# Attention in 32-query score tiles with one exponential per branch, and weight slabs split in place

## The diff under test

The attention is written anew; the feed-forward block and the experts stay as they are.

- Local scores: tiles of 32 queries of both heads (64 rows: the queries of a head stand against zeros in the other head's 64 rows), 41 keys each. Two such tiles share the 128 rows; 9 tiles lie side by side in one bank, 18 products per pair, after one product that writes the mask for all.
- Pooled scores: 3 products of 96 rows (48 queries of two heads interleaved in blocks), 144 keys.
- Each branch has one maximum, one subtraction (VectorE, PSUM to SBUF), one exponential (ScalarE, without the sum), one sum and one reciprocal (VectorE) per pair, and a normalisation on GpSimd (two instructions for the local branch).
- Value products of the local branch: 18 per pair, each 70 keys x 64 columns of v against 64 queries.
- q and k are loaded and transposed for two pairs at a time (128 rows), 192 positions of both pairs in a round; q and k take turns from pair to pair.
- The order of the pairs goes batch by batch, so that the first tile of the feed-forward block is complete after the first 4 pairs, and it is split before the attention ends.
- The weight slabs are loaded into the place of their low part and split there; ScalarE writes the high part (before: VectorE).

```diff
-    QT, NT = 96, 6
-    KSTEP, KW = 93, 111
+    SUB, LW = 32, 41
+    LT, KWIN = S // (2 * SUB), 70
+    OFF = (0, 29)
+    QB, NQB = 96, 2 * SD // 96
+    KD = SD // 2
+    GRP = 4
...
         @block.gpsimd
+            def normalise_local(p):
+                pool.wait_ge(loc_recip, p + 1)
+                wait(pool, probT, 4 * p - 4)
+                for e in range(2):
+                    if e:
+                        pool.wait_ge(vsum, p + 1)
+                        wait(pool, w_lo, min(p - SLAB_LO + 1, NWA))
+                    pr = slice(e * 2 * SUB, (e + 1) * 2 * SUB)
+                    last = pool.tensor_tensor(
+                        pwin[pr, p % 2, :, OFF[e]:OFF[e] + LW], ploc[pr, :, 0:LW],
+                        lrec[pr, p % 2, :].unsqueeze(2).to_broadcast([2 * SUB, LT, LW]), ALU.mult)
+                last.then_inc(loc_normed, 1)
+            def normalise_pooled(p):
+                pool.wait_ge(pool_recip, p + 1)
+                pool.wait_ge(loc_normed, p + 1)
+                pool.tensor_tensor(ppool[:, :, 0:SD], ppool[:, :, 0:SD],
+                                   prec[:, p % 2, :].unsqueeze(2).to_broadcast([QB, NQB, SD]), ALU.mult
+                                   ).then_inc(pool_normed, 1)
+            def period(p):
+                sum_v(p)
+                if 0 <= p - SLAB_LO < NWA:
+                    split_lo(p - SLAB_LO, raw_part(p - SLAB_LO, 0), raw_part(p - SLAB_LO, 1))
+                normalise_local(p)
+                normalise_pooled(p)
...
         @block.scalar
-            def exps(a):
-                for n in range(2 * nt):
-                    o = a.s2 * 2 * BANK + (n // 2) * stride + (n % 2) * w
-                    last = act.activation(prob[0:np_, a.s6, n * w:(n + 1) * w], ps[0:np_, o:o + w], ACT.Exp, scale=sc,
-                                          bias=nmax[0:np_, a.s6, n:n + 1], accum_out=ssum[0:np_, a.s6, n:n + 1])
+            def exp_local(p):
+                act.wait_ge(loc_shifted, p + 1)
+                act.activation(ploc[:, :, 0:LW], ploc[:, :, 0:LW], ACT.Exp, scale=SCALE).then_inc(loc_exped, 1)
+            def copy_probT(p, n, rows, cols):
+                act.wait_ge(probT, 4 * p + n + 1)
+                wait(act, pv, 3 * p - 1 + n if n < 2 else 3 * p + 1)
+                act.copy(pT[0:rows, n % 2, 0:cols], ps[0:rows, (PT_BANK + n % 2) * BANK:(PT_BANK + n % 2) * BANK + cols]
+                         ).then_inc(probT_out, 1)
+            def period(p):
+                t = turning(p) if p < NPAIR else None
+                if p:
+                    copy_probT(p - 1, 0, KD, NY0)
+                    copy_probT(p - 1, 1, KD, NY1)
+                if t:
+                    turned_copy(*t, 0, TURN_BANK)
+                if p < NPAIR:
+                    exp_local(p)
+                if t:
+                    turned_copy(*t, 1, TURN_BANK)
+                if p:
+                    copy_od(p - 1)
+                    copy_probT(p - 1, 2, KWIN, GRP * P)
+                if t:
+                    turned_copy(*t, 2, TURN_BANK)
+                if p:
+                    copy_probT(p - 1, 3, KWIN, GRP * P)
+                if p < NPAIR:
+                    exp_pooled(p)
+                if 0 <= p - SLAB_HI < NWA:
+                    split_hi(p - SLAB_HI, raw_part(p - SLAB_HI, 0), raw_part(p - SLAB_HI, 1))
...
         @block.vector
-                dve.tensor_scalar(sm, sm, 1e-9, None, ALU.add).then_inc(summed_eps, 1)
+            def shift_local(p):
+                dve.wait_ge(loc_maxed, p + 1)
+                wait(dve, loc_normed, p)
+                dve.tensor_tensor(ploc[:, :, 0:LW], local_scores(),
+                                  lmax[:, p % 2, :].unsqueeze(2).to_broadcast([P, LT, LW]), ALU.subtract
+                                  ).then_inc(loc_shifted, 1)
+            def sum_local(p):
+                dve.wait_ge(loc_exped, p + 1)
+                dve.tensor_reduce(lsum[:, p % 2, :], ploc[:, :, :], AXX, ALU.add).then_inc(loc_summed, 1)
...
         @block.tensor
+            def local_scores(p):
+                g, s = p // 2, p % 2
+                for n in range(2):
+                    pe.wait_ge(turned_out[n], 3 * g + 3)
+                wait(pe, loc_shifted, p)
+                pe.matmul(bank(0, LT * LW), spread[:, :], mask[:, :, :].rearrange("p t n -> p (t n)"),
+                          start=True, stop=True)
+                for t in range(LT):
+                    for e in range(2):
+                        k0 = win(t) + OFF[e]
+                        last = pe.matmul(ps[e * 2 * SUB:(e + 1) * 2 * SUB, t * LW:(t + 1) * LW],
+                                         qz[:, g % 2, s, 2 * t + e, :, :].rearrange("p h i -> p (h i)"), kT[:, g % 2, s, k0:k0 + LW],
+                                         start=False, stop=True, skip_group_check=True)
+                last.then_inc(loc_scored, 1)
+            def local_values(p, t, b, c, n, cols):
+                probs = pT[0:KWIN, n, cols:cols + P].rearrange("p (e h i) -> p e h i", e=2, h=2)
                 for h in range(2):
+                    last = pe.matmul(bank(b)[h * D:(h + 1) * D, c:c + 2 * SUB].rearrange("p (e i) -> p e i", e=2),
+                                     vwin[:, p % 2, t, h, :], probs[:, :, h, :], start=True, stop=True)
+                return last
+            def period(p):
+                t = turning(p) if p < NPAIR else None
+                if p < NPAIR:
+                    local_scores(p)
+                if p:
+                    turn_pooled(p - 1, 0)
+                    turn_pooled(p - 1, 1)
+                if t:
+                    next_turn(*t, 0)
+                if p < NPAIR:
+                    pooled_scores(p)
+                if t:
+                    next_turn(*t, 1)
+                if p:
+                    times_v_pooled(p - 1)
+                    turn_local(p - 1, 0)
+                if t:
+                    next_turn(*t, 2)
+                if p:
+                    turn_local(p - 1, 1)
+                    times_v_local(p - 1, 0)
+                    times_v_local(p - 1, 1)
...
+            pe.wait_ge(loc_shifted, NPAIR)
+            ffn_in(0, 0)
+            pe.wait_ge(pool_shifted, NPAIR)
+            ffn_in(0, 1)
+            period(NPAIR)
```

More of the change, by code:

```diff
@@ L229, in build @@
[L229 to L260, removed]
@@ L426, in load_slab @@
[L426 to L456, removed]
+            def load_raw(g, is_k):
+                raw, src = (kraw, k) if is_k else (qraw, q)
+                wait(sp, turned, 6 * g - 6 + 3 * is_k + 3 if g else 0)
+                for s in range(2):
+                    for h in range(2):
+                        sp.dma_start(raw[s * D:(s + 1) * D, :, :, h, :].rearrange("p c r d -> p (c r) d"),
+                                     rows_of(src, g, s, h)).then_inc(raw_in[is_k], 16)
@@ new lines, in load_slab @@
+            def load_slab(j, dst_in, dst_out, s):
+                sp.dma_start(dst_in.rearrange("p (kk n) -> p kk n", kk=NK), win_v[:, :, ds(j * P, P)]).then_inc(s, 16)
+                sp.dma_start(dst_out, w_out[ds(j * P, P), :]).then_inc(s, 16)
+            load_raw(0, 0)
+            load_raw(0, 1)
+            load_pooled(0)
+            load_windows(0)
+            load_small()
+            load_raw(1, 0)
+            load_raw(1, 1)
+            for p in range(NPAIR):
+                if p:
+                    load_windows(p)
+                if p + 1 < NPAIR:
+                    load_pooled(p + 1)
+                if p < NWA:
+                    wait(sp, w_hi, p - 1)
+                    load_slab(p, raw_part(p, 0), raw_part(p, 1), wraw_in[p % 2])
+                if p // 2 + 2 < NQUAD:
+                    load_raw(p // 2 + 2, p % 2)
@@ L520, in sum_v @@
-            def sum_v(a):
-                pool.wait_ge(v_in[a.par], a.gen * 64 + 64)
-                wait(pool, pv, 3 * a.p - 5)
-                rows = vdraw[:, :, :, :, :].rearrange("p c h r d -> p (c h) r d")
+            link(pool.tensor_copy(spread[:, :].rearrange("k (e h i) -> k e h i", e=2, h=2),
+                                  identb[0:2 * SUB, 0:2 * SUB].rearrange("k (e i) -> k e i", e=2).unsqueeze(2)
+                                  .to_broadcast([2 * SUB, 2, 2, SUB])))
+            for h in range(2):
+                pool.memset(qz[h * D:(h + 1) * D, 1, :, :, 1 - h, :], 0.0).then_inc(later_clear, 1)
@@ L530, in normalise @@
[L530 to L538 removed]
+                pool.wait_ge(vpair, p + 1)
@@ new lines, in sum_v @@
+                pool.tensor_tensor(vd[:, p % 2, :, :, :].rearrange("p h c d -> p (h c) d"), rows[:, :, 0, :],
+                                   rows[:, :, 1, :], ALU.add).then_inc(vsum, 1)
+            def normalise_local(p):
+                pool.wait_ge(loc_recip, p + 1)
+                wait(pool, probT, 4 * p - 4)
+                for e in range(2):
+                    if e:
[6 more added lines that the diff above has]
+                last.then_inc(loc_normed, 1)
@@ L563, in x_part_lo @@
```

(189 more changed lines are left out.)

514 lines of the change are left out of this document (207 added, 307 removed).

## What the kernel has to compute

```python
q_d, k_d, v_d = (x.reshape(B, H, Sd, factor, D).mean(axis=3) for x in (q, k, v))   # factor = 4
out_d = sm_attn(q_d, k_d, v_d)
out_up = np.repeat(out_d, factor, axis=2)
mask = np.abs(pos[:, None] - pos[None, :]) < factor
scores = np.where(mask, scale * np.matmul(q, k.transpose(0, 1, 3, 2)), -1e9)
attn = exp(scores - max); attn = attn / (sum + 1e-9)
x = out_up + np.matmul(attn, v)              # then [N, 512]

h = x @ w_in
g = h * np.tanh(softplus(h))
y = g @ w_out

logits = y @ w_gate + modality_bias[modality_id]
out[e's tokens] = gate_w * (relu(y @ w1[e]) @ w2[e])
```

## The kernel as it stood

| | |
|---|---|
| time, median of 3 runs | 925.46 us (923.11 to 927.7) |
| span of the profiled execution | 921.1 us |
| busy: TensorE, VectorE, ScalarE, GpSimd | 852.1, 506.0, 429.7, 210.7 us |
| instructions | 16050 |
| mean granted TensorE clock | 0.972 of full speed |

### One profiled run, no edit

How to read it: one execution, slowest core, us unless ns; L and a number is a source line. 1 busy time by engine, 2 the same in 40 slices (tenths; PEclk the granted TensorE clock), 3 DMA queues, 4 the chain that set the end, 5 groups by cost and what they waited for, 6 DMA issues and landing times.

```text
span 921.1 us, 16050 instructions
## 1 busy us (share of the span) xinstructions
PE 852.1 (93%) x4845; PEld 727.6 (79%) x4846; DVE 506.0 (55%) x1039; ACT 429.7 (47%) x1186; POOL 210.7 (23%) x202
## 2 busy tenths in 40 slices
PE   5787888888999999999999999999699999999994
PEld 3566666667998998998988998998578888888883
DVE  6999999963665565555555555568762111111110
ACT  3777767773555345445445445466053222222221
POOL 2566767643121001001001002000311111111110
PEclk9999999987999999999999999999899999999998
DMA  5555555320100000000000000212060111111110
GB/s 114 145 150 141 146 141 144 95 56 25 47 23 35 1 1 35 0 0 10 24 0 0 34 0 0 90 60 69 35 229 35 46 46 37 42 46 46 38 42 13
DMA packets 88197, 51.57 MB, mean 56 GB/s; under 512 B 64480, under 2 KB 77280, under 8 KB 88160
## 3 DMA queue, kind: packets, MB, share of 16 engines
q1 hardware_dynamic: 85040, 41.16, 16.0%
q0 software_dynamic: 3120, 9.96, 3.2%
HBM read 41.67 MB, written 9.70 MB: 56 GB/s over the span
## 4 chain that ended last, share of the span: by engine, by line
PE 77%; DVE 13%; issue 4%; ACT 2%; SPq 1%; POOL 1%; DVEq 1%; DMA 0%; ACTq 0%; POOLq 0%
PE ps L1443 8%; PE ps L1445 8%; PE ps L1444 8%; PE ps L1333 7%; PE ps L1334 7%; PE ps L1335 7%; PE ps L1309 7%; PE ps L1308 7%; PE ps L1314 7%; DVE ssum L895 3%; DVE smax L885 3%; DVE kdz L870 2%; PE ps L1234 2%; PE ps L1466 2%; PE ps L1350 1%
## 5 line engine op out<-in xcount | busy, mean ns | idle before, releaser
L729 ACT ACTIVATE Eb<-ps 128x384 f32<-128x384 f32 x96 | 47.2, 492 | 145.9 <-PE ps L1314 145.7
L992 DVE TENSOR_SCALAR Tb<-Eb 128x384 f32<-128x384 f32 x96 | 35.4, 369 | 131.1 <-ACT Eb L729 131.1
L659 ACT ACTIVATE prob<-ps,nmax 96x111 f32<-96x111 f32 (+1 forms) x256 | 87.8, 356 | 26.5 <-DVE nmax L889 26.3
L1309 PE MATMUL ps<-xh,WA 128*128 128x384 f32 x288 | 98.5, 342 | 0.0
L1308 PE MATMUL ps<-xh,WA 128*128 128x384 f32 x288 | 97.8, 340 | 0.0
L562 POOL TENSOR_TENSOR xl<-xT,xh 128x384 fp32r<-128x384 f32 x24 | 26.8, 1145 | 280.3 <-ACT xh L701 280.3
L1333 PE MATMUL ps<-WA,gh 128*128 128x512 f32 x216 | 86.8, 402 | 0.2 <-DVE gl L943 0.2
L1335 PE MATMUL ps<-WA,gl 128*128 128x512 f32 x216 | 85.4, 395 | 0.0
L1334 PE MATMUL ps<-WA,gh 128*128 128x512 f32 x216 | 85.2, 394 | 0.0
L738 ACT ACTIVATE Rb<-Tb 128x384 f32<-128x384 f32 x96 | 50.4, 525 | 60.8 <-DVE Tb L994 60.8
L1174 DVE TENSOR_TENSOR hTl<-ps,hTh 128x1024 fp32r<-128x1024 f32 x19 | 23.3, 1224 | 97.6 <-ACT hTh L792 97.6
(11 more groups left out here) (218 smaller groups left out, 2009.1 us busy)
## 6 DMA issues: line engine op xcount, KB each, us to landing
wsraw<-in_moe_w_dram SPq DMA_DIRECT2D x32, 256.0 KB, 3.3
vwin<-in_v_dram SPq DMA_DIRECT2D x32, 166.5 KB
qraw<-in_q_dram SPq DMA_DIRECT2D x32, 144.0 KB, 3.0
kraw<-in_k_dram SPq DMA_DIRECT2D x32, 144.0 KB, 3.1
vdraw<-in_v_dram SPq DMA_DIRECT2D x32, 144.0 KB
y_rows<-yrow SPq DMA_DIRECT2D x6, 768.0 KB, 3.6
wraw<-in_moe_w_in_dram SPq DMA_DIRECT2D x12, 256.0 KB, 5.6
wraw<-in_moe_w_out_dram SPq DMA_DIRECT2D x12, 256.0 KB, 3.4
```

The lines of the kernel that those rows point to most:

```text
L659: last = act.activation(prob[0:np_, a.s6, n * w:(n + 1) * w], ps[0:np_, o:o + w], ACT.Exp, scale=sc, bias=nmax[0:np_, a.s6, n:n + 1], accu ...
L1309: pe.matmul(dst, lo, xh[:, kk, :], start=False, stop=False)
```

## Forecast, written ahead of the run

The prediction took TensorE to bound the new attention, at about 9.2 us per pair with waits. From 925.5 us it took 37 us for the pairs and 6 us for the attention's end: 882 us, range 866 to 906.

## Timing with the edit

Change in run time: -5.2%.

The new kernel takes 877.69 us (median of 4 runs, 874.66 to 878.46) against 925.63 us before; the ratio is 0.9481, 95% interval 0.9459 to 0.9504, so 48 us less. The profiled execution spans 876.7 us (before 921.1). These two lie 44.4 us apart and not 47.9, for the one of before was the fastest of its four and that of after the slowest.

What follows compares the result with a forecast made beforehand.

Steps and rivals of the forecast that it cites:

- 6 us at the end: End of the attention: 6 us saved of the 27.5 us before the feed-forward block's first output product, by better filling.
- VectorE is nearest to the limit: Old attention: no engine alone the limit, VectorE nearest at 46.9 of 50 us busy; about 6.5 us per pair after.
- TensorE becomes the limit: New attention: TensorE needs 8.5 us per pair, 4.3 for score and value products, 4.2 for transposes, pooled products and mask.
- A small value product: New attention on TensorE: 0.12 us for each of 18 score and 18 value products per pair, 4.3 us together.
- 0.7 us of waits: New attention: waits at the single transpose bank and the normalised probabilities bring a pair from 8.5 to about 9.2 us.
- The strongest way to be slower: New attention: small products cost 255 ns, not 120; a pair 14 us, kernel about 960 us; chance of slower 0.05.

## Looking back

### Why the prediction of 882 us was right, and its reasons only in part

**Main cause of the outcome.** The attention got faster, from 11.70 to 9.27 us per pair of heads, because slow loads of v no longer held up a loop that each pair of heads went round once; the smaller amount of arithmetic was not needed for it. In that loop GpSimd sums rows of v, the sum frees the buffer for SyncE's next loads of v, and the next sum waits for all of them: 11.9 us in the kernel before. Part of these loads are the windows of v, the pieces that the local branch multiplies with. They had 111 partitions and ran on a few of the 16 DMA engines, at 54 GB/s for 5.5 us of a pair, and the loads behind them in the queue were held up. Cutting those loads in the old kernel into 96 and 15 partitions, with all else as it was, brought 28.0 of the 47.9 us (896.75 against 924.72). With two more edits in the old kernel, a semaphore of its own for the rows of v that GpSimd sums, and VectorE's addition of 1e-9 and negation of the maxima left out, it took 878.58 us, 46.1 us less, where the new kernel takes 877.69. The rewrite does all three in its own way: windows of 70 partitions, a separate semaphore, the 1e-9 as a column of the sum and a subtraction that reads PSUM. Its DMA engines show no flat stretch (busy tenths by quarter microseconds, new kernel, 117 to 127 us; before, the same view stood at 2 for 5.5 us):

```profile
DMA  9999999988799999999999999999999999999999
```

No run puts the three old forms back into the new kernel. That it owes its time to them is concluded from the old kernel, which reaches the same time with them alone.

**The size was right.** The forecast was 11.5 to 9.2 us per pair, worth 37 us, and 6 us at the end, 43 together; the medians differ by 47.9. The traces show 11.70 to 9.27 us per pair, worth 36.4, and a net 11.5 us for the end of the attention (18.4 us shorter) and its start (6.9 us later). The later start had not been forecast: the first loads now bring q and k of two pairs, and the chain from 14.8 to 19.1 us is one load of q of the next group, which TensorE waits for in its fixed order.

**"VectorE is nearest to the limit" before was the step that failed.** The forecast read this from VectorE's 46.9 busy us of 50, and counted the wait in the small additions (26 of them, 21.5 us in 100) as time that the change would win. But that wait filled time which the loop through the loads left over. With the additions alone left out the kernel took 924.44 us against 925.09, for the wait moved to the negation of the maxima (0.35 to 1.12 us each). With both kinds left out it took 926.12 against 925.14. Only once the loop was open did they count: with a separate semaphore for the rows that GpSimd sums the old kernel took 909.70 us, and without the two kinds as well 904.03. Once the windows' loads were cut in two, the semaphore and the small instructions together brought 18.2 us (896.75 to 878.58); how that divides between the two was not tried.

**The DMA share was read as an average.** That share is the busy share of the core's 16 DMA engines. The row of 100 to 150 us said 0.57 and 150 GB/s, and the forecast took no limit from it. By quarter microseconds it was 0.9 or more in some stretches and 0.2 in others, and the long stretches at 0.2 were the limit. GpSimd's largest wait, 23.8 us of the 100 from 100 to 200 us, for the windows of v, was the sign. It stands in the kernel before in the line of the sum of v:

```profile
L524 POOL TENSOR_TENSOR vdraw<-vdraw 72x512 f32<-72x512 f32 x9 | 11.4, 1268 | 26.0 <-DMA vwin<-in_v_dram 23.8 <-PE ps L1274 2.2
```

**"TensorE becomes the limit" at 8.5 us was wrong for the new kernel.** The amounts of work were forecast well. Busy time of the new kernel over 80 us:

```profile
60.00:140.00 80.00, 69.03 (x996) 59.25 (x995) 56.79 (x125) 56.32 (x123) 59.91 (x61) 0.92 1.04 178
```

At 9.27 us per pair that is 8.0 us for TensorE, 6.6 for VectorE, 6.5 for ScalarE and 6.9 for GpSimd, where the forecast had 8.5, 6.5, 6 and 7. A small value product, estimated at 0.12 us, took 0.073 in a row of 16, and 0.057 when 16 more were added. But none of the four engines is full. With each local value product computed twice, some 16 us more work for TensorE, the new kernel took 880.64 us, 3 us more. The loads set the pace instead: with most loads of q and k left out a pair took 8.5 us, and the first output product of the feed-forward block came 11.7 us earlier, at 164.6 us. A DMA share of 1.06 from 100 to 150 us and GpSimd's 15.0 us of waiting in 100 for its rows of v say the same. The forecast put 0.7 us of waits on top of its 8.5 us, at a transpose bank and at the probabilities; it took nothing for the loads. That this guess came out as 9.27 us was luck. In the old kernel with the three edits TensorE looks like the limit, with records that fill 50.0 of 50 us at 9.17 us per pair, though no run tests that. If so, the new tiles did save TensorE's time, and the saving went into waiting for loads.

**The strongest way to be slower did not occur.** The forecast named 960 us for the case that a small product costs the 255 ns of its record. The records overlap: in the new kernel one shows 235 ns, and 16 products (32 records) pass in 1.17 us.

### What to carry to other kernels

Where an engine waits for a load once per turn of a loop, follow the loop round (buffer freed, issue, landing, use) and compare its length with the period before believing the busiest engine. Look at the DMA share in slices much shorter than a turn: a flat stretch at a few engines' worth was here a transfer of 111 partitions, and cutting it into a part of 96 and a rest took two lines and the counts of the waits. A wait in a small VectorE instruction need not go away with that instruction: here it moved twice, to the next instruction of VectorE.

### What the runs showed of the hardware

- Loads of 111 partitions ran at 54 GB/s with a DMA share of 0.24; in 96 and 15 partitions the same bytes left no such stretch. While they ran, the issue of the weight slab behind them on the same queue took 2.95 us instead of 0.40.
- VectorE's small `tensor_scalar` between SBUF tiles ended 0.02 us after a GpSimd instruction, up to 3.1 us after its own start and past the ends of earlier GpSimd instructions that left no pause behind them. With the small ones gone the wait moved on to the copies of weight slabs, 0.41 to 1.37 us each.
- In the new kernel, with DMA share 1.06, a load of 144 KB (q) landed 6.3 us after its issue (before 3.1 us, median), though the traffic was only 166 GB/s against 150.
- Doubling a row of 16 small fp32 products (70 x 64 against 64 columns) at full clock added 0.91 us, 0.057 us each.
